# Moving GpSimd's low halves and VectorE's weight differences at the end of an attention stage, and the second sums of tokens from GpSimd to VectorE

### What does this kernel compute?

```python
# attention: batch 2, 8 heads, 768 rows, head size 64
mask = q_bucket[:, :, :, None] == k_bucket[:, :, None, :]
scores = np.where(mask, scale * np.matmul(q, k.transpose(0, 1, 3, 2)), -1000000000.0)
...
# feed-forward layer: 1536 tokens, d_model 512, d_ff 1536
rms = np.sqrt(np.mean(x * x, axis=-1, keepdims=True) + 1e-06)
xn = x / rms * rms_g
g = xn @ w_gate
silu = g * (1.0 / (1.0 + np.exp(-g)))
val = xn @ w_val
return (silu * val @ w_out).astype(np.float32)
```

### What was edited?

The low halves of the first tokens' operands start three units later on GpSimd, and the first of them waits until the last penalty has been made. VectorE's first six weight differences come one unit later, behind the last low halves of the exponentials. The four sums of the second batch's tokens leave GpSimd: VectorE makes them one at a time, behind products 4 and 8 of the fifth and the sixth pair.

```diff
--- before.py
+++ after.py
@@ -176,6 +176,7 @@
                                             signal("s_scaled"))
     s_rms_act, s_rms_pool = signal("s_rms_act"), signal("s_rms_pool")
     s_xt, s_xt_copy, s_x_sum = signal("s_xt"), signal("s_xt_copy"), signal("s_x_sum")
+    s_x_sum_dve = signal("s_x_sum_dve")
     s_x_hi, s_x_lo, s_w_sum = signal("s_x_hi"), signal("s_x_lo"), signal("s_w_sum")
     s_load = [signal(f"s_load{i}") for i in range(RAW)]
     s_hi, s_lo = signal("s_hi"), signal("s_lo")
@@ -436,6 +437,7 @@
         return EVEN_BANK if at % 2 == 0 else ODD_BANK
 
     SQUARES_AT = (3, 4, 5, 6, 7, 8)
+    SUM_PAIR, SUMS_AT = TURN_PAIR + 2, (4, 8)
     SPLIT_PAIR = FPAIRS - 1
     MOVE_Y_AT = {8: 1, 12: 0}
 
@@ -978,7 +980,7 @@
                            scale=rms_g[:, kk:kk + 1]).then_inc(s_xt_copy)
 
         def split_x_hi(b, n):
-            act.wait_ge(s_x_sum, 4 * (b + 1))
+            act.wait_ge(s_x_sum if b == 0 else s_x_sum_dve, 4)
             if b > 0:
                 act.wait_ge(s_prod, n_prod(b * FPAIRS - 1, PRODUCTS + n))
             act.copy(x_ops[:, n, 0], A_OPS[n]).then_inc(s_x_hi)
@@ -1245,6 +1247,24 @@
             dve.wait_ge(s_x_hi, PRODUCTS * b + n + 1)
             dve.tensor_tensor(x_ops[:, n, 1], A_OPS[n], x_ops[:, n, 0].bitcast(f32), ALU.subtract).then_inc(s_x_lo)
 
+
+        def sum_tokens(n):
+            a11, a21 = xr[:, 0:KH, 0:HALF], xr[:, 0:KH, HALF:S]
+            a12, a22 = xr[:, KH:KD, 0:HALF], xr[:, KH:KD, HALF:S]
+            if n == 0:
+                dve.wait_ge(s_xt_copy, 16)
+                dve.wait_ge(s_x_lo, PRODUCTS)
+                dve.tensor_tensor(xs[:, 0], a21, a22, ALU.add).then_inc(s_x_sum_dve)
+            elif n == 1:
+                dve.wait_ge(s_x_sum_dve, 1)
+                dve.tensor_tensor(xs[:, 1], xs[:, 0], a11, ALU.subtract).then_inc(s_x_sum_dve)
+            elif n == 2:
+                dve.wait_ge(s_x_sum_dve, 2)
+                dve.tensor_tensor(a21, a11, a21, ALU.subtract).then_inc(s_x_sum_dve)
+            else:
+                dve.wait_ge(s_x_sum_dve, 3)
+                dve.tensor_tensor(xs[:, 2], a12, xs[:, 1], ALU.subtract).then_inc(s_x_sum_dve)
+
         def split_item_lo(i, piece):
             cols = slice(0, ITEM) if piece is None else slice(piece * BANK, (piece + 1) * BANK)
             dve.wait_ge(s_hi, n_pieces(i, 1 if piece is None else piece))
@@ -1284,8 +1304,8 @@
             if prepare and j == NB - 1:
                 make_penalty(u + 1)
                 make_penalty(u + 2)
-            if UNITS <= u < UNITS + 3:
-                for i, piece in PUMP["attention", u]:
+            if UNITS + 1 <= u < UNITS + 4:
+                for i, piece in PUMP["attention", u - 1]:
                     split_item_lo(i, piece)
 
 
@@ -1378,6 +1398,8 @@
                     gate_values(pr, 1)
                 if at == 13:
                     act_split_lo(pr, 1)
+                if b + 1 < B and SUM_PAIR <= fp < SUM_PAIR + 2 and at in SUMS_AT:
+                    sum_tokens(2 * (fp - SUM_PAIR) + SUMS_AT.index(at))
                 for i, piece in PUMP["product", pr, at]:
                     split_item_lo(i, piece)
                 if b + 1 < B and fp == SPLIT_PAIR and at >= 9:
@@ -1580,20 +1602,21 @@
             pool.tensor_tensor(t4, b21, t2, ALU.subtract).then_inc(s_w_sum)
 
         def split_first_x_lo(n):
+            if n == 0:
+
+                pool.wait_ge(s_pen, UNITS)
             pool.wait_ge(s_x_hi, n + 1)
             pool.tensor_tensor(x_ops[:, n, 1], A_OPS[n], x_ops[:, n, 0].bitcast(f32), ALU.subtract).then_inc(s_x_lo)
 
-        def sum_tokens(b):
+        def sum_tokens():
             a11, a21 = xr[:, 0:KH, 0:HALF], xr[:, 0:KH, HALF:S]
             a12, a22 = xr[:, KH:KD, 0:HALF], xr[:, KH:KD, HALF:S]
-            pool.wait_ge(s_xt_copy, 8 * (b + 1))
-            if b > 0:
-                pool.wait_ge(s_x_lo, PRODUCTS * b)
+            pool.wait_ge(s_xt_copy, 8)
             pool.tensor_tensor(xs[:, 0], a21, a22, ALU.add).then_inc(s_x_sum)
-            pool.wait_ge(s_x_sum, 4 * b + 1)
+            pool.wait_ge(s_x_sum, 1)
             pool.tensor_tensor(xs[:, 1], xs[:, 0], a11, ALU.subtract).then_inc(s_x_sum)
             pool.tensor_tensor(a21, a11, a21, ALU.subtract).then_inc(s_x_sum)
-            pool.wait_ge(s_x_sum, 4 * b + 2)
+            pool.wait_ge(s_x_sum, 2)
             pool.tensor_tensor(xs[:, 2], a12, xs[:, 1], ALU.subtract).then_inc(s_x_sum)
 
 
@@ -1638,11 +1661,11 @@
             if h == NORM_HEAD and j == NB - 1:
                 scale_tokens(0)
             if h == HEADS - 2 and j == 1:
-                sum_tokens(0)
+                sum_tokens()
             if h == HEADS - 2 and j in (3, 5):
                 sum_weights(0, (j - 3) // 2)
-            if UNITS - 4 <= u < UNITS + 1:
-                split_first_x_lo(u - UNITS + 4)
+            if UNITS - 1 <= u < UNITS + 4:
+                split_first_x_lo(u - UNITS + 1)
             if j == NB - 2 and h + 2 < HEADS:
                 split_head(h + 2, "v")
         for n in (5, 6):
@@ -1650,8 +1673,6 @@
         for pr in range(1, PAIRS):
             if pr == 2:
                 scale_tokens(1)
-            if pr == TURN_PAIR + 4:
-                sum_tokens(1)
             for side in range(2):
                 sum_weights(pr, side)
 
```

### What did one profiled run look like?

One profiled execution on the slowest core, in us unless ns is written; L12 is line 12 of the kernel. 1 busy time (PEld: TensorE's weight loads), 2 busy tenths in 40 slices (PEclk: granted clock), 3 DMA queues, 4 the chain that ended last, 5 costly groups with the idle time before them and its releaser, 6 DMA issues.

```text
span 726.3 us, 12482 instructions
## 1 busy us (share of the span) xinstructions
PE 686.9 (95%) x4081; PEld 626.7 (86%) x4081; DVE 572.6 (79%) x1064; ACT 460.8 (63%) x926; POOL 287.6 (40%) x490
## 2 busy tenths in 40 slices
PE   4999999999999998899999799999999999899997
PEld 4899999999899976789999798999999987688886
DVE  1989899889799998697777779767577766499994
ACT  2888888889888878664454256534334444387872
POOL 6544545455744585673424623132132002112201
PEclk9999999999999999799999999999999998899999
DMA  5031220214020000122121221721122437589991
GB/s 153 23 100 41 80 87 23 89 51 145 23 89 23 23 23 1 58 88 88 61 83 33 86 59 31 258 65 54 59 88 87 142 118 277 188 295 394 372 353 36
DMA packets 43876, 78.99 MB, mean 109 GB/s; under 512 B 3993, under 2 KB 22433, under 8 KB 43808
## 3 DMA queue, kind: packets, MB, share of 16 engines
q1 hardware_dynamic: 41680, 74.26, 30.6%
q0 software_dynamic: 1280, 3.65, 1.4%
q10 hardware_dynamic: 848, 0.22, 0.1%
HBM read 63.99 MB, written 8.39 MB: 100 GB/s over the span
## 4 chain that ended last, share of the span: by engine, by line
PE 53%; DVE 5%; issue 1%; ACT 1%; DMA 1%; POOL 0%; POOLq 0%; DVEq 0%; ACTq 0%
PE psum L732 22%; PE psum L753 13%; PE psum L872 6%; PE psum L912 6%; DVE w_split L1251 2%; PE psum L773 1%; PE psum L889 1%; DMA xr<-y_rows,gather_row 1%; PE psum L764 1%; DVE x_ops L1246 1%; PE psum L849 1%; PE psum L656 0%; DVE u L1338 0%; PE psum L672 0%; PE psum L813 0%
## 5 line engine op out<-in xcount | busy, mean ns | idle before, releaser
L732 PE MATMUL psum<-x_ops,w_split 128*128 128x384 f32 x1008 | 190.7, 342 | 5.7 <-DVE tokens L1338 4.3
L732 PEld LDWEIGHTS psum<-x_ops,w_split 128*128 128x128 f32 x1008 | 179.5, 191 | 13.2 <-DVE tokens L1338 5.8
L1251 DVE TENSOR_TENSOR w_split<-weight_raw,w_split 128x512 fp32r<-128x512 f32 (+1 forms) x158 | 144.0, 946 | 2.7 <-ACT w_split L997 2.7
L997 ACT CAST w_split<-weight_raw 128x512 fp32r<-128x512 f32 (+1 forms) x158 | 107.5, 725 | 20.2 <-PE psum L753 18.1
L1220 DVE CUSTOM_DVE_ANT_0 masked<-psum,penalty 128x768 f32<-128x768 f32 x96 | 91.3, 951 | 24.6 <-issue 12.9
L956 ACT CAST et_hi<-psum 128x384 fp32r<-128x384 f32 x192 | 88.7, 488 | 32.8 <-PE psum L642 32.3
L1229 DVE TENSOR_TENSOR et_lo<-psum,et_hi 128x384 fp32r<-128x384 f32 x192 | 97.1, 545 | 2.7 <-ACT et_hi L956 2.3
L963 ACT ACTIVATE exps<-masked,row_bias 128x768 f32<-128x768 f32 x96 | 91.2, 950 | 6.7 <-DVE row_bias L1220 6.6
L642 PE MATMUL psum<-ident,exps 128*128 128x128 f32 x576 | 91.9, 273 | 3.0 <-DVE et_lo L1229 2.0
L753 PE MATMUL psum<-w_split,act_hi 128*128 128x512 f32 x288 | 91.6, 399 | 0.0
L1575 POOL TENSOR_TENSOR weight_raw<-weight_raw 128x256 f32<-128x256 f32 x24 | 19.2, 800 | 151.2 <-DVE w_split L1251 98.4
(11 more groups left out here) (178 smaller groups left out, 1273.4 us busy)
## 6 DMA issues: line engine op xcount, KB each, us to landing
weight_raw<-in_moe_w_dram SPq DMA_DIRECT2D x46, 512.0 KB, 5.8
q_lh<-q_hl SPq DMA_DIRECT2D x32, 192.0 KB, 3.0
weight_raw<-in_moe_w_gate_dram SPq DMA_DIRECT2D x12, 512.0 KB, 3.6
weight_raw<-in_moe_w_val_dram SPq DMA_DIRECT2D x12, 512.0 KB, 3.5
weight_raw<-in_moe_w_out_dram SPq DMA_DIRECT2D x12, 512.0 KB, 3.6
xs<-in_moe_w_dram SPq DMA_DIRECT2D x9, 512.0 KB, 6.0
raw_more<-in_moe_w_dram SPq DMA_DIRECT2D x9, 512.0 KB, 5.7
v_raw<-in_v_dram SPq DMA_DIRECT2D x8, 384.0 KB, 4.8
```

Of the source, the lines that this page charges most:

```text
L732: m = pe.matmul(psum[:, bank_of(at), 0:HALF], weight(i + of_sums, part)[:, w], x_ops[:, n, x_part, kk], start=(n in (0, 1, 4) and kk == 0 ...
L997: act.copy(weight(i, 0)[:, cols], raw_of(i)[:, cols]).then_inc(s_hi)
L1251: dve.tensor_tensor(weight(i, 1)[:, cols], raw_of(i)[:, cols], weight(i, 0)[:, cols].bitcast(f32), ALU.subtract).then_inc(s_lo)
```

### How long did it take before?

| what | value |
|---|---|
| time, median of 3 runs | 727.08 us (726.94 to 727.39) |
| the profiled execution: its own time, its span | 728.45 us, 726.3 us |
| TensorE (PE) busy | 686.9 us, 95% |
| VectorE (DVE) busy | 572.6 us, 79% |
| ScalarE (ACT) busy | 460.8 us, 63% |
| GpSimd (POOL) busy | 287.6 us, 40% |
| chain that ended last: PE, DVE | 53%, 5% |
| `split_item_lo` on VectorE (L1251), 128x512 | 158 times, 144.0 us, mean 946 ns |

### What was predicted before the run?

Where the change acts, TensorE was taken to bound the kernel, except where VectorE holds it up. From 727.1 us, 4.2 us (second sums) and 2.2 us (end of the attention) came off, giving 720.7 us, range 716.5 to 724.5.

### Did it help?

Run time went down by 0.53%.

| | before | changed |
|---|---|---|
| median | 725.96 us (10 runs, 724.12 to 729.0) | 722.56 us (10 runs, 719.05 to 725.62) |
| ratio | | 0.9947, 95% interval 0.9928 to 0.9966 |
| the profiled execution: its own time, its span | 728.45 us, 726.3 us | 725.62 us, 723.9 us |

The change makes the kernel 0.53% faster, by the ratio some 3.9 us (2.5 to 5.2); the medians differ by 3.4 us. The forecast was 720.7 us, 6.4 us less than 727.1. Single executions of one kernel differ by 5 to 7 us, and both profiled executions are among the longest of their kernel, so the traces are read here by stages and the totals by the timed runs. Lines L1251 and L1211 of the kernel before are L1271 and L1213 in the changed one.

A forecast was written before the change was run, and what follows sets the result against it.

The forecast's parts named there:

- the 4.2 us that were forecast for them: Second tokens' sums moved to VectorE: about 5.5 us of wait and clock gone, 1.3 us charged, net gain 4.2 us.
- GpSimd's sums slow VectorE's weight differences, and TensorE waits for VectorE: At the second tokens' sums: four differences take 1.74 us each against 0.68 alone; TensorE's resulting 3.82 us wait should go.
- Clock: Behind the wait at the second sums: 0.83 granted over 10 us, 1.7 us of full speed lost, which should go.
- VectorE pays 1.3 us of its four sums on TensorE's path: Second sums on VectorE: 1.0 us each, 4 us in all over two pairs, 1.3 us of it charged to the path.
- At the end of the attention both waits shrink, 3 us: Penalty stretched from 0.40 to 1.77 us and TensorE's 2.00 us wait for the last low halves shrink; about 3 us.
- Only 0.8 us of it is given back, net 2.2 us saved: Ahead of the products: differences collide with more GpSimd low halves, GpSimd's last operands come later; 0.8 us back, net 2.2.
- The clock at the first products stays at its lower level: As the products begin: clock at 0.50, its lower level of 1.2 GHz, stays so, only earlier; nothing counted.

### Why was the prediction half right?

**The cause of the measured gain is the move of the second tokens' sums off GpSimd.** With that move alone the kernel took 719.7 us, ratio 0.9916 (0.9888 to 0.9943), 6.1 us below the kernel before. The rest of the change, at the end of the attention, saved nothing: alone it made the kernel 3.2 us slower (729.66 us, ratio 1.0044, 1.0016 to 1.0073). The whole change is at 0.9947 (0.9928 to 0.9966). That the time fell near the forecast is in part luck: the sums brought more than the 4.2 us that were forecast for them, and the end of the attention cost time where 2.2 us were to be saved.

- *GpSimd's sums slow VectorE's weight differences, and TensorE waits for VectorE: right.* Four differences of 128x512 took 6.94 us beside GpSimd's sums and 2.48 us once VectorE made the sums itself; TensorE's wait of 3.82 us went. The forecast's 1.74 us each is a mean, though: three of the four took 1.87, 2.34 and 2.28 us, and the last, with GpSimd's sums over, 0.68 us. That it is GpSimd's running and not the order of the sums was shown by giving GpSimd four operations of the same size on an idle buffer at the same place: the four differences took 5.83 us, TensorE waited 3.04 us again, and the kernel lost 5.8 us against the changed one (728.44 us, ratio 1.0027). The Trainium skill, "SBUF — State Buffer", section "SBUF: two separate sides", says of a VectorE operation with two SBUF inputs and a GpSimd operation that reads SBUF that whichever starts first holds a shared pair of ports for its whole instruction, and the other blocks. By that rule the trace agrees: the differences that began beside a sum ended 0.54 to 0.56 us after that sum had ended, which is about the length of an undisturbed difference, and one difference went through for each sum.
- *Clock: right in kind and size.* The granted clock read 0.83 over 410 to 420 us in the kernel before, behind the wait, and 1.00 in the changed one. From a weight difference ahead of the sums, at 391.32 us, to a run of 18 matmuls well behind them, at 426.12 us, the kernel before took 34.80 us; the changed one, from 392.19 to 421.35 us, took 29.16 us. That is 5.6 us; the prediction had 5.5 us for wait and clock together.
- *VectorE pays 1.3 us of its four sums on TensorE's path: too high.* The sums took 0.95 to 1.22 us each, as estimated at 1.0, but none opened a wait of TensorE where it stood. What shows is later: ScalarE waited 1.08 us for the last sum, and the matmuls near 440 us stood 5.1 us ahead in place of 5.6, so about 0.6 us was paid. By the trace this part brought 5.0 us net, where 4.2 us had been forecast.
- *At the end of the attention both waits shrink, 3 us: right as far as it went.* The penalty fell from 1.77 to 0.41 us, and from the penalty at 275.01 us to the end of the last low halves of the exponentials the kernel before took 17.6 us (to 292.62), the changed one 14.6 us (276.73 to 291.29).
- *Only 0.8 us of it is given back, net 2.2 us saved: wrong, and this is the step that failed.* The prediction named the collision of the weight differences with GpSimd's low halves and then gave it a price without following VectorE's list. Between the last low halves of the exponentials and the first product VectorE has six weight differences, and behind them the last reduction, for which the product waits. In the kernel before, with GpSimd mostly idle beside them, the six took 4.9 us (2.40 and 2.48). With GpSimd's low halves late they took 6.8 us (5.22 and 1.57); the last reduction began only at 298.40 us, and the first product waited 3.70 us, where it had waited 0.65 us. From the end of the last low halves to the first product it was 5.8 us before and 7.7 us in the changed kernel. So 1.9 us was given back in place of 0.8, and of the 3.0 us there were 1.1 left at the first product and 0.8 at the weight difference ahead of the second sums (115.5 us from the penalty, against 116.3). That last difference is no more than the spread: two executions with the old code at the end of the attention took 116.3 us (before) and 114.9 us (the sums alone) over the same stretch. With GpSimd's low halves back at their early place the first four differences took 2.49 us in place of 5.22, the wait was 0.66 us, and the kernel took 720.26 us, ratio 0.9906 (0.987 to 0.9942) against 0.9947 (0.9928 to 0.9966). So the move of the low halves is the costly part by the medians and by the trace, though the two intervals overlap at their edges.
- *The clock at the first products stays at its lower level: not as forecast.* The granted clock read 0.71 over 290 to 300 us and 0.78 over 300 to 310 us in the kernel before, and 0.98 and 0.85 in the changed one. But with the sums alone, whose end of the attention has the old code, it read 0.83 and 1.00, and from the penalty to the difference ahead of the sums that execution took 114.9 us against 116.3 us. So the low clock there differs between executions of the same code, and the reading of 0.50 over 298 to 302 us that the prediction leant on came from one execution.

What stays open: of the 3.2 us that the end of the attention costs alone, its trace shows none up to the second sums (115.7 against 116.3 us from the same penalty). The three executions with late low halves took 315.9, 315.9 and 316.5 us from the second sums to the end, the three with early ones 314.4, 310.7 and 312.9 us. The code there is the same, and all of that difference lies in one stretch, the routing between about 600 and 645 us. From the second sums to VectorE's last move of `y_t` ahead of the routing it was 190.8 to 191.1 us in all six, and from ScalarE's 128x1024 cast (644.77 us in the kernel before) to the end 81.5 or 81.6 us in all six. The stretch between took 41.8 us before, 43.5 us in the changed kernel, 38.3 us with the sums alone, 43.5 us with the end of the attention alone, 43.9 us with the idle work and 40.6 us with GpSimd's low halves early. The clock falls there in each of them at other places, and the wait for the first gathered tokens is 3.70 us before, 4.20 us in the changed kernel and absent with the sums alone. Whether that is chance or follows from the first part of the kernel, three traces on each side do not settle.

### What carries over to other kernels?

Before moving work off a contended engine or behind an event, write down what stands behind it in the slowed engine's own list. Here a wait of 2.0 us was removed and one of 0.65 us grew to 3.70 us, as six operations that took 4.9 us together took 6.8 us beside GpSimd. Adding idle work on the suspected engine tells in one run whether its mere running is the cause; here it cost 5.8 us. Look at slowed operations one by one: a mean of 1.74 us hid three of about 2 us and one of 0.68 us. Where single executions spread by 5 us, as here, price a stage from several traces and the total from timed runs.

### What did the runs show of the hardware?

- A weight difference of VectorE, with two SBUF inputs, that began while a GpSimd operation of 128x768 ran ended 0.54 to 0.56 us after that operation: at 406.52 and 408.73 us beside sums that ended at 405.98 and 408.18 us in the kernel before, and at 292.99 and 295.83 us beside low halves that ended at 292.44 and 295.28 us in the changed one. So it took 1.8 to 2.3 us, by how much of the other operation was left, and 0.68 us with GpSimd idle. A bf16 penalty with one tensor input that began beside a low half of GpSimd took 1.77 us in place of 0.40 (kernel before, at 280.71 us) and ended 0.22 us after it.
```profile
290.61 1.83 POOL L1609 TENSOR_TENSOR x_ops<-xr,x_ops 128x768 fp32r<-128x768 f32 x1
291.20 1.79 DVE L1271 TENSOR_TENSOR w_split<-weight_raw,w_split 128x512 fp32r<-128x512 f32 x1
...
293.16 2.12 POOL L1609 TENSOR_TENSOR x_ops<-xr,x_ops 128x768 fp32r<-128x768 f32 x1
293.52 2.31 DVE L1271 TENSOR_TENSOR w_split<-weight_raw,w_split 128x512 fp32r<-128x512 f32 x1
```
- VectorE's low halves that read PSUM are not slowed by GpSimd: in the changed kernel two of 128x384 took 1.02 us beside a GpSimd low half, and 1.01 us without one.
```profile
275.80 1.01 DVE L1231 TENSOR_TENSOR et_lo<-psum,et_hi 128x384 fp32r<-128x384 f32 x2
...
282.54 1.85 POOL L1609 TENSOR_TENSOR x_ops<-xr,x_ops 128x768 fp32r<-128x768 f32 x1 [0.42 <-DVE penalty L1213]
...
283.27 1.02 DVE L1231 TENSOR_TENSOR et_lo<-psum,et_hi 128x384 fp32r<-128x384 f32 x2
```
- Removing this wait of TensorE paid more than its length: with 3.8 us of wait gone the matmuls behind it came 5.6 us sooner, as the clock no longer fell behind it (1.00 over 410 to 420 us in place of 0.83).
